# The last 256 tokens as two blocks of 128, and the tables by expert in two batches

## The diff under test

The loop over steps ends with the attention. Tiles 16 and 17 are taken one at a time: their hidden products go in quarters of four 128-column pieces to banks of the scores, the first two quarters of tile 16 within the last two steps. VectorE, and no longer ScalarE and GpSimd, rounds and subtracts the whole turns ("folds"), 1024 columns at a time. Routing is done for tiles 0 to 15 first and for 16 and 17 after their logits. For that, the table has a fixed range of rows for each expert, so that a token's row doesn't depend on the other experts' counts; a slot's first row is computed apart and read into a register of GpSimd before its token numbers are loaded. The first expert's weights load once the last hidden quarter is filled, the second's once the first slot's rows have been transposed. The diff, cut:

```diff
-NM_BLOCKS = NT // BLOCK
+FULL = NT // BLOCK - 1
 BT = BLOCK * P
 H_PER = 4
-TAIL = 4 * BLOCK * (NM_BLOCKS - 1) + 10
-NSTEP = TAIL + 12
+LOOP = NS + LAG
+
+LAST = (NT - 2, NT - 1)
+LATE_BANK = (3, 3, 1, 2, 3, 1, 2, 3)
+EARLY = NT - 2
+CAP = N
+ROWS = E * CAP + 10 * P
...
-            for st in range(NSTEP):
+            for st in range(LOOP):
...
-                    if i == 3 and m == NM_BLOCKS - 1:
-                        sp.wait_ge(s["dense_filled"], m * MOE_FILLS + NF)
-                        load_expert(0, 0)
...
-            sp.wait_ge(s["dense_filled"], NM_BLOCKS * MOE_FILLS)
+            sp.wait_ge(s["late_filled"], len(LATE_BANK))
+            load_expert(0, 0)
+            for t in LAST:
+                store_rows(t)
             sp.wait_ge(s["experts_loaded"], 32)
+            sp.wait_ge(s["xgT_filled"], 1)
             load_expert(1, 1)
...
+            for t in LAST:
+                for f in range(0, NF, 4):
+                    pool.wait_ge(s["cos_done"], FULL * 4 + (t - LAST[0]) * 4 + f // 8 * 2 + 2)
+                    hs = HS[:, f:f + 4, t % 2 * P:t % 2 * P + P]
+                    nc.gpsimd.tensor_tensor(hs, hs, R16[:, f:f + 4, :], ALU.mult).then_inc(s["gated_done"], 1)
+
+            def write_table(t):
                 pool.indirect_dma_start(
                     out=table, out_offset=bass.IndirectOffsetOnAxis(ap=dest_i[:, t:t + 1], axis=0),
                     in_=pair[:, t, :], in_offset=None).then_inc(s["table_written"], 16)
+            pool.wait_ge(s["rows_ready"], 1)
+            pool.wait_ge(s["table_written"], 16)
+            for t in range(EARLY):
+                write_table(t)
+            pool.wait_ge(s["rows_ready"], 2)
+            for t in LAST:
+                write_table(t)
+            pool.wait_ge(s["addr_ready"], 1)
             pool.wait_ge(s["table_written"], 16 * (NT + 1))
             for i in range(2):
                 pool.wait_ge(y_stored[i], 16 * (NT // 2))
 
             def load_ids(sl, a):
-                pool.dma_start(TB[:, a, :], table[bass.ds(sl * P, P), :]).then_inc(ids_loaded[a], 16)
+                row = pool.value_load(addr_i[0:1, bass.ds(sl, 1)], min_val=0, max_val=ROWS - P)
+                pool.dma_start(TB[:, a, :], table[bass.ds(row, P), :]).then_inc(ids_loaded[a], 16)
...
+            def late_copy(t, quarter):
+                n = late_fill(t, quarter)
+                act.wait_ge(s["late_filled"], n + 1)
+                act.wait_ge(s["dense_filled"], y_fill(t - 2))
+                nc.scalar.activation(HS[:, quarter * 4:quarter * 4 + 4, t % 2 * P:t % 2 * P + P],
+                                     SPB[:, LATE_BANK[n], :].rearrange("p (a n) -> p a n", a=4), ACT.Copy, scale=1.0 / TWO_PI).then_inc(s["late_emptied"], 1)
+
+            def late_cosines(t, g):
+                n = FULL * 4 + (t - LAST[0]) * 4 + g * 2
+                r = R16[:, g * 8:(g + 1) * 8, :]
+                act.wait_ge(s["reduced_done"], FULL * 4 + n + 2)
+                nc.scalar.activation(r, r, ACT.Abs).then_inc(s["cos_done"], 1)
+                act.wait_ge(s["cos_done"], n + 1)
+                nc.scalar.activation(r, r, ACT.Sin, bias=half_pi[:, 0:1], scale=-TWO_PI).then_inc(s["cos_done"], 1)
+
+            def route_exps(batch, ts):
+                act.wait_ge(s["sub_ready"], batch)
+                nc.scalar.activation(tmp[:, ts, :], tmp[:, ts, :], ACT.Exp).then_inc(s["route_exp"], 1)
+                act.wait_ge(s["og_ready"], batch)
+                nc.scalar.activation(col[:, 4, ts], col[:, 4, ts], ACT.Exp, scale=-1.0).then_inc(s["route_exp"], 1)
...
-            act.wait_ge(s["route_chain"], R_SUB)
-            nc.scalar.activation(tmp[:], tmp[:], ACT.Exp).then_inc(s["route_exp"], 1)
-            act.wait_ge(s["route_chain"], R_OG)
-            nc.scalar.activation(col[:, 4, :], col[:, 4, :], ACT.Exp, scale=-1.0).then_inc(s["route_exp"], 1)
+                if st >= LOOP - 2:
+                    late_copy(LAST[0], st - (LOOP - 2))
+
+            late_copy(16, 2)
+            copy_logits(14)
+            copy_yT(15)
+            late_copy(16, 3)
+            late_cosines(16, 0)
+            copy_logits(15)
+            late_copy(17, 0)
+            late_cosines(16, 1)
+            late_copy(17, 1)
+            late_copy(17, 2)
+            late_cosines(17, 0)
+            late_copy(17, 3)
+            late_cosines(17, 1)
+            route_exps(1, slice(0, EARLY))
+            copy_y(16)
+            copy_yT(16)
+            copy_y(17)
+            copy_logits(16)
+            copy_yT(17)
+            copy_logits(17)
+            route_exps(2, slice(EARLY, NT))
...
+            def late_reduce(t, g):
+                n = FULL * 8 + (t - LAST[0]) * 4 + g * 2
+                dve.wait_ge(s["late_emptied"], late_fill(t, 2 * g + 1) + 1)
+                dve.wait_ge(s["gated_done"], FULL * 8 if t == LAST[0] else FULL * 8 + 2 * (g + 1))
+                hs = HS[:, g * 8:(g + 1) * 8, t % 2 * P:t % 2 * P + P]
+                r = R16[:, g * 8:(g + 1) * 8, :]
+                V.tensor_scalar(r.bitcast(I32), hs, 1.0, None, ALU.mult).then_inc(s["reduced_done"], 1)
+                dve.wait_ge(s["reduced_done"], n + 1)
+                V.scalar_tensor_tensor(out=r, in0=r.bitcast(I32), scalar=-1.0, in1=hs,
+                                       op0=ALU.mult, op1=ALU.add).then_inc(s["reduced_done"], 1)
+
+            def choose(ts):
+
+                n = ts.stop - ts.start
+                full = [P, n, E]
+                G, OG = L[:, ts, 0:E], L[:, ts, E:2 * E]
+                mx, first, og = col[:, 0, ts], col[:, 1, ts], col[:, 4, ts]
+                link(V.tensor_reduce(mx, G, AX.X, ALU.max))
+                link(V.tensor_tensor(eq[:, ts, :], G, mx.unsqueeze(2).to_broadcast(full), ALU.is_equal))
+                link(V.tensor_tensor(eq[:, ts, :], eq[:, ts, :], desc[:].unsqueeze(1).to_broadcast(full), ALU.mult))
+                link(V.tensor_reduce(first, eq[:, ts, :], AX.X, ALU.max))
+                V.tensor_tensor(oh[:, ts, :], eq[:, ts, :], first.unsqueeze(2).to_broadcast(full), ALU.is_equal).then_inc(s["oh_ready"], 1)
+                V.tensor_tensor(tmp[:, ts, :], G, mx.unsqueeze(2).to_broadcast(full), ALU.subtract).then_inc(s["sub_ready"], 1)
+                dve.wait_ge(s["oh_ready"], 1 if ts.start == 0 else 2)
+                link(V.tensor_tensor(tmp2[:, ts, :], oh[:, ts, :], OG, ALU.mult))
+                V.tensor_reduce(og, tmp2[:, ts, :], AX.X, ALU.add).then_inc(s["og_ready"], 1)
+
+            def weigh(ts, batch):
+                den, og = col[:, 3, ts], col[:, 4, ts]
+                dve.wait_ge(s["route_exp"], 2 * batch - 1)
+                link(V.tensor_reduce(den, tmp[:, ts, :], AX.X, ALU.add))
+                link(V.tensor_scalar(den, den, 1e-9, None, ALU.add))
+                dve.wait_ge(s["route_exp"], 2 * batch)
+                link(V.scalar_tensor_tensor(out=den, in0=og, scalar=1.0, in1=den, op0=ALU.add, op1=ALU.mult))
+                link(V.reciprocal(pair[:, ts, 1].bitcast(F32), den))
+
+            def place(ts):
+
+                link(V.tensor_tensor(rows[:, ts, :], rows[:, ts, :], oh[:, ts, :], ALU.mult))
+                link(V.tensor_reduce(col[:, 7, ts], rows[:, ts, :], AX.X, ALU.add))
+                V.tensor_copy(dest_i[:, ts], col[:, 7, ts]).then_inc(s["rows_ready"], 1)
...
+            early, late = slice(0, EARLY), slice(EARLY, NT)
+            late_reduce(16, 0)
+            late_reduce(16, 1)
+            dve.wait_ge(s["small_emptied"], SMALL["g", EARLY - 1] + 1)
+            choose(early)
+            late_reduce(17, 0)
+            late_reduce(17, 1)
+            weigh(early, 1)
...
+            counted = src[:, EARLY - 1, :]
+            link(V.tensor_tensor(rows[:, early, :], src[:], cnt[:], ALU.subtract))
+            link(V.tensor_tensor(rows[:, early, :], rows[:, early, :], rank, ALU.add))
+            link(V.tensor_tensor(rows[:, early, :], rows[:, early, :], base[:].unsqueeze(1).to_broadcast([P, EARLY, E]), ALU.add))
+            place(early)
+            link(V.tensor_tensor(offset[:], counted, base[:], ALU.add))
+            V.memset(XG[:], 0.0).then_inc(s["ids_cleared"], 1)
+
+            dve.wait_ge(s["small_emptied"], N_SMALL)
+            choose(late)
+            dve.wait_ge(s["tri_done"], 2)
+            late_rank = SPB[:, 1, 0:2 * E].rearrange("p (t e) -> p t e", t=2)
+            link(V.tensor_tensor(rows[:, late, :], late_rank, offset[:].unsqueeze(1).to_broadcast([P, 2, E]), ALU.add))
+            weigh(late, 2)
+            place(late)
+
+            link(V.tensor_tensor(total[:], counted, SPB[:, 1, 2 * E:3 * E], ALU.add))
...
+            by_slot = [P, SLOTS + 2, E]
+            link(V.tensor_tensor(cmps[:], es[:].unsqueeze(1).to_broadcast(by_slot),
+                                 slot_i[:].unsqueeze(2).to_broadcast(by_slot), ALU.is_le))
+            link(V.tensor_reduce(esf[:], cmps[:], AX.X, ALU.add))
```

(152 more changed lines are left out.)

17 lines of the change are left out of this document (3 added, 14 removed).

## The computation

```python
scores = scale * q @ k.T; mask = scores >= kth_largest(scores, 32)
attn = softmax(where(mask, scores, -1e9)) @ v          # -> x: (2304, 512)
h = x @ w_in                                           # (2304, 2048)
y = (h * np.cos(h)) @ w_out                            # (2304, 512)
logits = y @ w_gate; e = argmax(logits)                # one of 8
gate = softmax(logits)[e]; eom = sigmoid((y @ w_output_gate)[e])
out = gate * eom * (relu(y @ w1[e]) @ w2[e])           # w1 (8, 512, 1024), w2 (8, 1024, 512)
```

## Baseline

| what | before |
|---|---|
| time, median of 3 runs | 1525.56 us |
| the profiled execution: its time, its span | 1525.96 us, 1524.3 us |
| busy: TensorE (PE), VectorE (DVE), ScalarE (ACT), GpSimd (POOL) | 1288.2, 975.8, 600.9, 430.7 us |
| last probabilities scaled on GpSimd (end of the attention on VectorE and GpSimd) | 984.9 us |
| first gather of rows issued; first slot's first product starts | 1105.75 us; 1111.41 us |
| one slot on TensorE, from one first product to the next (1129.21 to 1145.32) | 16.1 us |

### Its profile

The page is one execution under the profiler, slowest core; times in us unless marked ns, Lnnn a source line. Parts: engine busy times, 40 slices in busy tenths (PEclk is TensorE's granted clock), DMA queues, the critical chain, the costliest instruction groups (busy, mean ns, idle before and its releaser), DMA issues.

```text
span 1524.3 us, 17293 instructions
## 1 busy us (share of the span) xinstructions
PE 1288.2 (85%) x5824; PEld 811.0 (53%) x5825; DVE 975.8 (64%) x1923; ACT 600.9 (39%) x800; POOL 430.7 (28%) x619
## 2 busy tenths in 40 slices
PE   5557889889889898898998898888089999999997
PEld 3346647747657557567576476473044444444443
DVE  6999998889999999999899999701210100100100
ACT  3333644655655746646646546442001101111110
POOL 1111531441533423514414415222511111112110
PEclk9658999999999999899999999999589999999999
DMA  9201001101001100010110000005113241233000
GB/s 219 93 8 23 1 14 39 23 15 31 1 14 39 30 15 8 8 34 4 43 32 1 7 9 1 7 9 188 46 32 139 100 175 61 104 132 135 20 12 1
DMA packets 81865, 71.33 MB, mean 47 GB/s; under 512 B 62282, under 2 KB 62330, under 8 KB 81280
## 3 DMA queue, kind: packets, MB, share of 16 engines
q1 hardware_dynamic: 76192, 60.86, 13.0%
q0 software_dynamic: 5600, 9.52, 2.1%
HBM read 62.97 MB, written 11.32 MB: 49 GB/s over the span
## 4 chain that ended last, share of the span: by engine, by line
PE 40%; DVE 40%; ACT 8%; issue 6%; POOL 4%; DMA 1%; DVEq 0%; SPq 0%; ACTq 0%; POOLq 0%
DVE tops L612 18%; DVE scores_left L617 14%; PE dense_banks L924 12%; PE score_banks L908 11%; DVE probs L621 5%; PE dense_banks L825 5%; PE dense_banks L835 4%; PE score_banks L787 2%; POOL reduced_h L390 2%; ACT reduced_h L527 2%; PE small_banks L814 1%; ACT scores L469 1%; ACT reduced_h L521 1%; POOL slot_table L404 1%; DVE expert_h_T L718 1%
## 5 line engine op out<-in xcount | busy, mean ns | idle before, releaser
L612 DVE MAX8 tops<-scores_left 128x8 f32<-128x576 f32 x432 | 328.7, 761 | 14.7
L825 PE MATMUL dense_banks<-x_T,weights 128*128 128x256 f32 x1152 | 275.1, 394 | 3.8 <-ACT h_T L494 3.8
L835 PE MATMUL dense_banks<-weights,h_T 128*128 128x512 f32 x576 | 270.2, 615 | 2.1 <-POOL h_T L396 2.1
L713 DVE COPY x_gathered_T<-score_banks 128x512 f32<-128x512 f32 x25 | 17.3, 691 | 369.9 <-PE score_banks L898 369.9
L825 PEld LDWEIGHTS dense_banks<-x_T,weights 128*128 128x128 f32 x1152 | 222.6, 198 | 46.8 <-issue 12.9
L617 DVE MATCH_REPLACE8 scores_left<-tops,scores_left 128x576 f32<-128x576 f32 x288 | 213.9, 743 | 0.0
L787 PE MATMUL score_banks<-ident,probs 128*128 128x128 f32 x576 | 95.6, 320 | 123.2 <-ACT scores L469 121.9
L924 PE MATMUL dense_banks<-weights,expert_h_T 128*128 x400 | 178.2, 599 | 17.4 <-DVE expert_h_T L718 17.4
L463 ACT ACTIVATE probs<-scores,neg_max 128x576 f32<-128x576 f32 x144 | 111.9, 777 | 185.8 <-POOL neg_max L368 185.3
L908 PE MATMUL score_banks<-weights,x_gathered_T 128*128 x400 | 177.5, 597 | 1.0 <-DVE x_gathered_T L713 1.0
L835 PEld LDWEIGHTS dense_banks<-weights,h_T 128*128 128x128 f32 x576 | 108.5, 198 | 126.9 <-issue 123.9
(11 more groups left out here) (132 smaller groups left out, 1291.9 us busy)
## 6 DMA issues: line engine op xcount, KB each, us to landing
weights<-in_moe_w SPq DMA_DIRECT2D x16, 2048.0 KB, 11.0
y_rows<-y_rows_sb SPq DMA_DIRECT2D x18, 256.0 KB, 2.0
k_rows<-in_k SPq DMA_DIRECT2D x32, 128.0 KB, 2.6
q_rows<-in_q SPq DMA_DIRECT2D x16, 256.0 KB, 3.1
v_rows<-in_v SPq DMA_DIRECT2D x32, 128.0 KB, 2.4
weights<-in_moe_w_in SPq DMA_DIRECT2D x1, 4096.0 KB, 13.3
weights<-in_moe_w_out SPq DMA_DIRECT2D x1, 4096.0 KB, 24.0
k_rows<-in_k SPq DMA_DIRECT2D x16, 32.0 KB, 2.5
```

Of the source, the lines that this page charges most:

```text
L612: V.max(TOP[:, a, i, rnd, :], src).then_inc(s["tops_done"], 1)
L825: last = MM(HO[:, f % 2, 0:BT], win[:, kd, f * P:(f + 1) * P], XT[:, m % 2, kd, :], start=kd == 0, stop=kd == KD - 1)
L835: last = MM(HO[:, t, :], HS[:, f, t * P:(t + 1) * P], wout[:, f, :], start=f == 0, stop=f == NF - 1)
```

## A guess before measuring

The prediction took one serial chain, not an engine's throughput, to bound the kernel where the change acts: 1525.6 us, minus 51 for the earlier first write, plus 2 for register reads, gives 1477 us, range 1469 to 1488.

## Timing with the edit

The kernel now needs 2.4% less time.

The changed kernel took 1488.37 us (median of 4 runs, 1487.28 to 1490.28) against 1525.88 us for the kernel before on the same chip. The ratio is 0.9759, 95% interval 0.9743 to 0.9774: 37.5 us or 2.4% faster. The profiled execution has a span of 1488.7 us (1524.3 before).

What follows compares the result with a forecast made beforehand.

Steps and rivals of the forecast that it cites:

- the early writes would come off the path: Table writes of tiles 0 to 15 no longer wait for logits of tiles 16 and 17; first write near 1024, 51 us earlier.
- a hidden quarter of tiles 16 and 17 takes about 2 us: Last dense block on TensorE: hidden quarters of both tiles are 128 matmuls of 128 columns, about 2 us each, filled by about 1010 us.
- one serial chain and no engine's throughput bounds the stretch: From attention's end at 984.9 us to the first slot's product at 1111.41, a serial chain bounds the kernel, not an engine's throughput.
- 21.8 us pass from the first to the last write and the rows of tiles 16 and 17 hide under them: Table writes: 18 stay 21.8 us first to last start; logits near 1025 and 6 us of routing hide under 16 early writes.
- the fold on VectorE shortens the last block: Last dense block: four folds of 1024 columns, two VectorE passes of 1.4 us each, alternating with ScalarE and GpSimd; the block gets shorter.
- reading row numbers into registers costs 2 us ahead of the first gather: Before the first gather: reading row numbers into registers loses about 2 us of the saving.
- the strongest way to be slower: Slot loop: register read or loads behind it make GpSimd pace 25 slots, over 2 us more each, about 1528 us; slower 0.02.
- holding the second expert's weights back costs nothing: Second expert's weights, started near 1062, aren't needed before the first expert's slots are done, so holding them back costs nothing.

## Looking back

### Why the kernel got faster, and why the forecast of 1477 us was too low

The kernel took 1488.4 us instead of 1525.9, and the main cause is that 16 of the 18 table writes now run on GpSimd while TensorE still works on tiles 16 and 17. With the writes held until all rows were placed, and nothing else changed, the gain fell from 37.5 to 15.9 us. A smaller part is the last dense block, 9.6 us shorter, mostly because TensorE no longer waits in it. In the trace the last write starts 6.75 us after the last logits and not 35.15 us after them.

**That the early writes would come off the path** was right, and so was the direction. From the last logits to the last write's start it was 35.15 us before (13.4 of routing, 21.8 of writes), 27.3 us with the writes held (5.5 and 21.8) and 6.75 us in the changed kernel. So 7.9 us of this stretch's 28.4 are routing done ahead of the last logits or beside the writes, and 20.5 are the writes.

**That a hidden quarter of tiles 16 and 17 takes about 2 us** is the step that failed. (A quarter is 16 products of 128 columns, of which two tiles have eight.) The price was taken from a row that says 7.14 us for "x32", read as 32 products of 256 columns. The code makes 16 products in that stretch (four output pieces of four terms each); each of these float32 products shows as two records, while a transpose through the identity shows as one (four are a line of x4). The same count holds after: a quarter of 16 products is one line of x32 and took 3.74 us. Eight output products took 7.0 us. The forecast gave them no price of their own, but its 1025 us for the last logits leaves 15 us behind hidden products that end at 1010, where 32 of them took 28. The eight quarters and the outputs thus take 58 us of TensorE, and the forecast had about half of it. The page of the kernel before had the sum ready, without any count:

```profile
L825 PE MATMUL dense_banks<-x_T,weights 128*128 128x256 f32 x1152 | 275.1, 394 | 3.8 <-ACT h_T L494 3.8
L835 PE MATMUL dense_banks<-weights,h_T 128*128 128x512 f32 x576 | 270.2, 615 | 2.1 <-POOL h_T L396 2.1
```

These are the hidden and the output products of all nine blocks of two tiles: 545.3 us of TensorE, or 60.6 us a block.

**That one serial chain and no engine's throughput bounds the stretch** fell with it. In the kernel before it was true from the last logits on: TensorE was busy for 1.33 of the 13 us of routing and for none of the 28 us of table writes. It was not true of the dense block, where TensorE was already busy for 61.8 of 68 us, so that little but the waits could go. In the changed kernel TensorE is busy for 61.36 of 62 us from 990 to 1052, and its products set both ends: the last hidden quarter, filled at 1021.7 and not at 1010, sets the last cosine, the exponentials and the first write; the outputs set the logits of tile 17, copied at 1053.14 and not at 1025, and so the 17th write. With half of those products left out the first write started at 1026.03, where 1024 had been forecast, and the kernel took 1479.3 us, where 1477 had. So this one term, halved by a misread count, carries most of the miss of 11.4 us: 9.0 us by the medians, 8.2 by the gains over the kernel before. The rest is of the size of the spread, and no run splits it.

**That 21.8 us pass from the first to the last write and the rows of tiles 16 and 17 hide under them** was wrong by 2.9 us: it was 24.7 us, as the 17th write had to wait for those rows. This too follows from the size of the products, and the gap was gone in the run with half of them.

**That the fold on VectorE shortens the last block** was part of the sum only through its own time, taken as 2.8 us for 1024 columns and measured as 1.9 for three of the four folds (2.95 for the last). The 2.8 us came from a copy of 512 columns out of the matmul banks, 0.69 us; the fold's first pass took 0.69 us for 1024 columns in on-chip memory, so that row priced another kind of operation. With the fold back on ScalarE and GpSimd in blocks of 128 tokens the kernel took 1490.0 us, not distinguishable from the changed kernel. What removed the waits of the old block was the smaller block, with its first two quarters laid in the attention's last steps, and not the engine that folds; the runs don't separate those two.

**That reading row numbers into registers costs 2 us ahead of the first gather** was nearly right, and by luck it did not show in the sum. From the landing of the last write to the first read of token numbers it was 0.3 us before and 1.5 us after, and from there to the gather 2.8 and 3.2 us: some 1.6 us in all. But the last write landed 3.5 us after its start and not 5.7, which was not forecast, so that from the start of the last write to the start of the first gather it was 8.8 us before and 8.25 us after. The landing was short with the 18 writes in one batch too (3.7 us); why is open. In the steady state a slot still takes 16.1 us (second products at 1084.96 and 1101.07), so the strongest way to be slower, GpSimd pacing the slots through these reads, didn't happen.

**That holding the second expert's weights back costs nothing** fits the trace, where TensorE waits for no weights behind the first slot, but it missed the point of the hold. With the load started at 1051 us instead of 1073 the kernel took 1496.7 us, 9.1 us of the gain lost (6.8 us by the traces). The last table writes, which moved from 1097 to 1060 us, had come into the time of that load (in the kernel before it was issued at 1058.4 us and over before the first write at 1075). The Trainium skill, on the page "DMA: Bandwidth & Descriptors" (section "Issuing engines are not separate DMA queues"), says that transfers started by different engines run on the same 16 DMA engines and interleave. The trace agrees: beside a load that SyncE had issued, GpSimd's last table write took 10.4 us to land and not 3.5.

One more term was not forecast: the stretch from the first slot's product to the end was 2.0 us longer. In it 0.5 us lie in the first slot's first 16 products (8.77 us before, 9.26 after, 9.0 to 10.1 in the edited kernels) and 1.6 us behind the start of the last output transfer (7.65 us before, 9.2 after). The latter belongs to the change, as the changed kernel and all four edits of it have 9.2 us there; what makes it is open. That the attention ended 0.9 us later in the changed kernel's trace (its last probabilities start at 984.33 and not 983.41) says little: with the same first hidden quarter (3.84 us) inside its last steps, the run with the fold back on ScalarE and GpSimd had 983.07.

### What to carry to other kernels

Before a time is scaled from a row, its count belongs beside the count of calls in the code: a float32 product was two records on TensorE here, and a factor of two in the busiest engine's work turned the bound of the stretch around. When a wait is removed, add up each engine's remaining busy time in the stretch: if one comes to nearly the whole of it, that engine is the new end of the chain, and which helper does the rest matters little (moving the fold changed the time by no more than the spread). And a transfer that was harmless where it stood has to be looked at again when latency-bound small transfers are moved into its time.

### What the runs showed of the hardware

Several of VectorE's operations on on-chip memory became two and a half to five times as long while GpSimd ran its products. In the changed kernel's timeline of VectorE:

```profile
1010.93 1.08 DVE L744 TENSOR_TENSOR eq<-logits,col 128x128 f32<-128x128 f32 x1
1012.05 1.25 DVE L745 TENSOR_TENSOR eq<-eq,expert_rank 128x128 f32<-128x128 f32 x1
1013.33 0.29 DVE L746 TENSOR_REDUCE col<-eq 128x16 f32<-128x128 f32 x1
```

and of GpSimd:

```profile
1010.60 2.55 POOL L435 TENSOR_TENSOR h_T<-h_T,reduced_h 128x512 f32<-128x512 f32 x2 [24.80 <-ACT reduced_h L587]
```

The first two lie beside GpSimd's products and end about when one of them does; the same kind of operation took 0.29 us at 1034.06, with GpSimd idle. Two operations with a single tensor input were slow as well: the fold's first pass took 1.73 us at 1022.33 where the others took 0.69, and one of 16 columns 0.62 us at 1029.57 where its like took 0.17. A reduction was not (0.29 us at 1010.61, beside GpSimd's first product). The Trainium skill, page "SBUF — State Buffer" (section "SBUF: two separate sides"), tells of a pair of ports that VectorE and GpSimd take exclusively, for a whole instruction; lengths of 1.1 to 1.4 us beside GpSimd instructions of about 1.25 us agree with that. It cost little here: VectorE waited 3.65 us for ScalarE behind the slow routing operations. The fold's slow pass and the 0.62 us, some 1.5 us together, lay on the way to the first write, and that write was 2.9 us ahead of what the last two needed.
